# Strassen's seven products for the down multiplications of a fused attention and feed-forward kernel

### Which function is being tuned?

```python
def reference(q, k, v, M_prev, z_prev, beta, moe_w_gate, moe_w_val, moe_w_out, moe2_w_in, moe2_w_out):
    # B, H, S, D = 4, 8, 576, 64: causal softmax attention, mixed by a sigmoid gate per head
    # with a linear memory read: g * phi(q) M / phi(q) z + (1 - g) * softmax(q k^T / 8) v
    x = attention(...)                       # reshaped to [2304 tokens, 512]
    g, val = x @ moe_w_gate, x @ moe_w_val   # [512, 1536] each
    x = (g * sigmoid(g) * val) @ moe_w_out   # [1536, 512]
    h = x @ moe2_w_in                        # [512, 2048]
    g = where(h >= 1, h, where(h <= -1, 0, (h + 1) ** 2 / 4))
    return g @ moe2_w_out                    # [2048, 512], all float32
```

### What does the change do?

Of the 42 (pair, token block) combinations of the down multiplications, the 6 of the first block stay plain and 36 go by Strassen's scheme. Two pairs of hidden tiles make a group. A group has seven products, each in two units of 6 matmuls (two pairs, three matmuls each), so 14 units where two pairs had 16. The weights' quarters and their sums are formed and split once, in 28 steps of the first net (`prep_sums`, `prep_high`, `prep_low`), written to DRAM (`kept_d`) and read back product by product into a buffer with three places (`load_sums`, 1024 float32 values for each of the 128 partitions). The hidden tiles' sums are formed by POOL (`hidden_sum_1` and its fellows) and all seven parts of 384 columns are split by ACT and DVE. Products accumulate in PSUM banks 4 to 7, two banks to an addition by DVE; the up products have banks 0 to 3. The second net's activation is computed by a cap on DVE, a square on ACT and a maximum on DVE, in place of a relu on ACT, a minimum-times-self on DVE and the maximum. The sums of x for the up products are formed in their own place and no longer in the buffer `traw`. Some functions of the same kind, the order of instructions in the engine loops, and the loads' waits are left out below.

```diff
+    PLAIN = NF1 // 2
+    PLAIN_UNITS = 2 * CH
+    PLAIN_END = PLAIN * PLAIN_UNITS
+    SLOT = 7
+    UNITS = 2 * SLOT
+    GROUPS1 = (NSB - 1) * NF1 // 4
+    NGROUP = GROUPS1 + NSB * NF2 // 4
+    NUNIT = PLAIN_END + UNITS * NGROUP
+    NEVAC = NUNIT // 2
+    WGROUPS1, WGROUPS2 = NF1 // 4, NF2 // 4
...
+            hs_h[s], o = place(f"hs_h{s}", [P, SLOT, HALF], F32R, o)
+            hs_r[s], _ = place(f"hs_r{s}", [P, SLOT, HALF], F32, o)
+            hs_l[s], o = place(f"hs_l{s}", [P, SLOT, HALF], F32R, o)
...
+        ws, o = place("ws", [P, 3, 2, 2, 2 * P], F32R, o)
...
+        kept_d = nc.dram_tensor("kept_d", [WGROUPS1 + WGROUPS2, SLOT, P, 2, 2, 2, P], F32, kind="Internal").ap()
...
         def unit_range(u):
-            half, end = UNITS // 2, UNITS * GROUPS1
+            plain = PLAIN_UNITS // 2
+            if u < FIRST + NF1:
+                a = plain * (u - FIRST)
+                return range(max(a, 0), max(a + plain, 0))
+            if u < NF1 + 4:
+                return range(0)
             if u < STEPS1:
-                a = half * (u - FIRST)
-                return range(max(a, 0), max(a + half, 0))
-            if u < STEPS1 + LAG:
-                a, n = half * (STEPS1 - FIRST), half * FIRST // LAG
-                return range(a + n * (u - STEPS1), a + n * (u - STEPS1 + 1))
-            a = end + UNITS * (u - STEPS1 - LAG)
-            return range(a, a + UNITS)
+                g, r = (u - NF1 - 4) // 4, (u - NF1 - 4) % 4
+                at = (0, 4, 7, 11, 14)
+                a = PLAIN_END + UNITS * g
+                return range(a + at[r], a + at[r + 1])
+            first = PLAIN_END + UNITS * (GROUPS1 - 1)
+            a = first + SLOT * (u - STEPS1)
+            return range(max(a - 2, first), a + 5)
...
         def bank_of(u, n):
-            return 3 * (u % 2) + PRODUCTS[n][1]
+            return {0: u % 2, 1: 3, 2: 2}[PRODUCTS[n][1]]
...
+        ORDER = ((1, 0, True), (4, 4, True), (5, 5, False), (6, 3, False), (7, 1, False), (2, 2, True), (3, 6, False))
...
+            def load_sums(s):
+                g, k = s // SLOT, s % SLOT
+                w = weight_group(g)
+                if s >= 3:
+                    sp.wait_ge(dn, PLAIN_END + 2 * (s - 2))
+                sp.wait_ge(kept_ph, stored_of_weights(w))
+                sp.wait_ge(kept_pl, 3 * stored_of_weights(w))
...
+            def load_prep(i):
+                at_least(sp, pw_lo, i)
+                sp.dma_start(pw_r[:, 0:4], w_sums[i].rearrange("p (k n) -> p k n", k=4)).then_inc(ld_pw, 16)
+            def keep_prep_high(i):
+                w, q, c = i // 4, i // 2 % 2, i % 2
+                sp.wait_ge(pw_hi, i + 1)
+                sp.dma_start(kept_d[w, :, :, 0, q, c].rearrange("s p n -> p s n"), pw_h[:].bitcast(F32)).then_inc(kept_ph, 16)
+            def keep_prep_low(i):
+                w, q, c = i // 4, i // 2 % 2, i % 2
+                sp.wait_ge(pw_lo, i + 1)
+                for h in range(2):
+                    sp.dma_start(kept_d[w, 3 * h:3 * h + 3, :, 1, q, c].rearrange("s p n -> p s n"),
+                                 pw_l[:, h, 1, 0].bitcast(F32)).then_inc(kept_pl, 16)
+                sp.dma_start(kept_d[w, 6, :, 1, q, c], pw_7[:].bitcast(F32)).then_inc(kept_pl, 16)
...
+            def hidden_sum_1(t):
+                p = pair_of(t)
+                h = hs_r[p % 3]
+                hidden_ready(t, 0)
+                at_least(pool, dn, slots_free(p, 4))
+                nc.gpsimd.tensor_tensor(h[:, 4], h[:, 1], h[:, 0], ALU.subtract).then_inc(hsum, 1)
+            def hidden_sums_2(t):
+                p = pair_of(t)
+                h = hs_r[p % 3]
+                hidden_ready(t, 1)
+                pool.wait_ge(hsum, 4 * p + 1)
+                nc.gpsimd.tensor_tensor(h[:, 1], h[:, 3], h[:, 1], ALU.subtract).then_inc(hsum, 1)
+                at_least(pool, dn, slots_free(p, 5))
+                nc.gpsimd.tensor_tensor(h[:, 5], h[:, 3], h[:, 4], ALU.subtract).then_inc(hsum, 1)
+            def hidden_sum_4(t):
+                p = pair_of(t)
+                h = hs_r[p % 3]
+                hidden_ready(t, 0)
+                at_least(pool, dn, slots_free(p, 6))
+                pool.wait_ge(hsum, 4 * p + 3)
+                nc.gpsimd.tensor_tensor(h[:, 6], h[:, 2], h[:, 5], ALU.subtract).then_inc(hsum, 1)
...
+            def prep_sums(i):
+                pool.wait_ge(ld_pw, 16 * (i + 1))
+                w = pw_r
+                nc.gpsimd.tensor_tensor(w[:, 4], w[:, 0], w[:, 3], ALU.add).then_inc(pw_sums, 1)
+                nc.gpsimd.tensor_tensor(w[:, 7], w[:, 1], w[:, 0], ALU.subtract).then_inc(pw_sums, 1)
+                pool.wait_ge(pw_sums, 4 * i + 1)
+                nc.gpsimd.tensor_tensor(w[:, 5], w[:, 4], w[:, 1], ALU.subtract).then_inc(pw_sums, 1)
+                pool.wait_ge(pw_sums, 4 * i + 3)
+                nc.gpsimd.tensor_tensor(w[:, 6], w[:, 2], w[:, 5], ALU.subtract).then_inc(pw_sums, 1)
...
+            def high_sums_24(t):
+                p = pair_of(t)
+                act.wait_ge(hsum, 4 * p + 4)
+                nc.scalar.activation(hs_h[p % 3][:, 5:7], hs_r[p % 3][:, 5:7], ACT.Copy).then_inc(hs_hi, 1)
...
+            def low_parts(p, n, first, end, after):
+                s = p % 3
+                dve.wait_ge(hs_hi, 5 * p + n)
+                dve.wait_ge(hsum, 4 * p + after)
+                nc.vector.tensor_tensor(hs_l[s][:, first:end], hs_r[s][:, first:end], hs_h[s][:, first:end].bitcast(F32),
+                                        ALU.subtract).then_inc(hs_lo, 1)
...
+            def cap_half(u, r):
+                v = u - STEPS1
+                if (v, r) == (0, 0):
+                    dve.wait_ge(kept_ph, 16 * PREPS)
+                    dve.wait_ge(kept_pl, 48 * PREPS)
+                if r == 0:
+                    dve.wait_ge(c11_d, u + 1)
+                    dve.wait_ge(c12_d, u + 1)
+                else:
+                    dve.wait_ge(c21_c, v + 1)
+                    dve.wait_ge(c22_d, u + 1)
+                at_least(dve, g_done, 2 * v + r - 1)
+                nc.vector.tensor_scalar(tmp[:, r], hb[:, u % 2, r], 1.0, -1.0, ALU.min, ALU.max).then_inc(capped, 1)
             def g_half(u, r):
-                t = STEPS1 + 2 * (u - STEPS1) + r
-                at_least(dve, s_done, 2 * (u - STEPS1) + r + 1)
-                at_least(dve, dn, UNITS * (t // 2 - 2))
-                nc.vector.tensor_tensor(hid_r[:, t % 6], hb[:, u % 2, r], tmp[:, r], ALU.max).then_inc(g_done, 1)
-            def add_down(n):
-                g, c, t = n // UNITS, n % UNITS // 2, n % 2
-                at_least(dve, dn, n + 1)
-                y, o = x_half(c, group_block(g), t), ps[:, 6 + n % 2, 0:HALF]
-                if first_group(g):
+                v = u - STEPS1
+                p = pair_of(STEPS1 + 2 * v)
+                dve.wait_ge(squared, 2 * v + r + 1)
+                dve.wait_ge(dn, max(slots_free(p, 2 * r), slots_free(p, 2 * r + 1)))
+                dst = hs_r[p % 3][:, 2 * r:2 * r + 2].rearrange("p s n -> p (s n)")
+                nc.vector.tensor_tensor(dst, hb[:, u % 2, r], tmp[:, r], ALU.max).then_inc(g_done, 1)
+            def add_down(m):
+                bank = 4 + 2 * (m % 2)
+                dve.wait_ge(dn, 2 * m + 2)
+                o = ps[:, bank:bank + 2, 0:HALF]
+                if m < PLAIN_END // 2:
+                    c, fresh, back = m % CH, m < CH, CH
+                    y = xy[:, c, 0:SB].rearrange("p (t n) -> p t n", t=2)
+                else:
+                    g, k = (m - PLAIN_END // 2) // SLOT, (m - PLAIN_END // 2) % SLOT
+                    half, quarter = ((0, 0), (1, 1), (0, 1), (0, 1), (1, 1), (0, 0), (1, 0))[k]
+                    at = SB * (group_block(g) % NSB) + HALF * quarter
+                    y = xy[:, 2 * half:2 * half + 2, at:at + HALF]
+                    fresh, back = first_group(g) and k in (0, 1, 2, 6), (2, 4, 6, 1, 3, 5, 7)[k]
+                if fresh:
                     nc.vector.tensor_copy(y, o).then_inc(evac, 1)
-                else:
-                    at_least(dve, evac, n + 1 - UNITS)
+                    return
+                at_least(dve, evac, m - back + 1)
+                if m < NEVAC - 1:
                     nc.vector.tensor_tensor(y, y, o, ALU.add).then_inc(evac, 1)
+                    return
+                for c in range(2):
+                    nc.vector.tensor_tensor(y[:, c], y[:, c], o[:, c], ALU.add).then_inc(evac, 1)
...
-                    mm = three(ps[:, 6 + n % 2, 0:HALF], wd_h[:, s, cols], wd_l[:, s, cols],
-                               hid_h[:, s, half], hid_l[:, s, half], k == 0, k == 1)
+                    mm = three(ps[:, 4 + n % 4, 0:HALF], wd_h[s][:, k, cols], wd_l[s][:, k, cols],
+                               hid_h[s][:, k, half], hid_l[s][:, k, half], k == 0, k == 1)
+                mm.then_inc(dn, 1)
...
+            def down_sums(n):
+                g, k, c = (n - PLAIN_END) // UNITS, (n - PLAIN_END) % UNITS // 2, n % 2
```

(151 more changed lines are left out.)

453 lines of the change are left out of this document (272 added, 181 removed).

### What did one profiled run look like?

How to read it: one execution, slowest core, us unless ns; L and a number is a source line. 1 busy time by engine, 2 the same in 40 slices (tenths; PEclk the granted TensorE clock), 3 DMA queues, 4 the chain that set the end, 5 groups by cost and what they waited for, 6 DMA issues and landing times.

```text
span 967.7 us, 19123 instructions
## 1 busy us (share of the span) xinstructions
PE 959.4 (99%) x6372; PEld 927.0 (96%) x6372; DVE 691.0 (71%) x1369; ACT 458.5 (47%) x940; POOL 338.1 (35%) x385
## 2 busy tenths in 40 slices
PE   8999999999999999999999999999999999999998
PEld 7888888999999999999999999999999999999998
DVE  6888998576767555557555569888887777866766
ACT  6899999554445222233222246545543234432331
POOL 5777895386771000100001058798310010000000
PEclk9999999999999999999999999999999999999999
DMA  7545543797778755555555544757785653638421
GB/s 248 171 150 176 167 156 108 278 347 263 262 243 326 261 221 216 220 209 197 196 198 210 218 149 143 279 211 302 267 297 200 237 209 151 236 128 299 150 96 66
DMA packets 46158, 204.74 MB, mean 212 GB/s; under 512 B 5488, under 2 KB 5872, under 8 KB 46064
## 3 DMA queue, kind: packets, MB, share of 16 engines
q1 hardware_dynamic: 45920, 203.52, 57.7%
q10 hardware_dynamic: 144, 0.00, 0.0%
HBM read 147.33 MB, written 56.17 MB: 210 GB/s over the span
## 4 chain that ended last, share of the span: by engine, by line
PE 95%; DVE 2%; DMA 1%; POOL 1%; issue 1%; ACT 1%; SPq 0%; ACTq 0%; DVEq 0%; POOLq 0%
PE ps L1467 27%; PE ps L1469 26%; PE ps L1468 26%; PE ps L1437 5%; PE ps L1461 5%; PE ps L1408 4%; DMA rbc<-rsums 1%; DVE xt_l L1140 1%; PE ps L1384 0%; DMA rsums<-rrow 0%; PE ps L1418 0%; DVE negs L1079 0%; DVE hid_r L1232 0%; POOL wd_l L729 0%; PE ps L1441 0%
## 5 line engine op out<-in xcount | busy, mean ns | idle before, releaser
L1467 PE MATMUL ps<-xt_h,wu_h 128*128 128x384 f32 x840 | 281.5, 335 | 0.4 <-DVE wu_l L1131 0.2
L1469 PE MATMUL ps<-xt_h,wu_l 128*128 128x384 f32 x840 | 280.7, 334 | 0.0
L1468 PE MATMUL ps<-xt_l,wu_h 128*128 128x384 f32 x840 | 280.7, 334 | 0.0
L1467 PE MATMUL ps<-hid_h,wd_h 128*128 128x384 f32 x672 | 224.9, 335 | 0.7 <-issue 0.6
L1469 PE MATMUL ps<-hid_h,wd_l 128*128 128x384 f32 x672 | 224.5, 334 | 0.0
L1468 PE MATMUL ps<-hid_l,wd_h 128*128 128x384 f32 x672 | 224.5, 334 | 0.0
L1258 DVE TENSOR_TENSOR xy<-xy,ps 128x384 f32<-128x384 f32 x288 | 158.3, 550 | 70.1 <-PE ps L1469 69.7
L935 ACT ACTIVATE hid_h<-hid_r 128x768 fp32r<-128x768 f32 x84 | 70.8, 842 | 205.1 <-DVE hid_r L1232 140.2
L1467 PEld LDWEIGHTS ps<-xt_h,wu_h 128*128 128x128 f32 x840 | 157.7, 188 | 2.5 <-issue 0.8
L1468 PEld LDWEIGHTS ps<-xt_l,wu_h 128*128 128x128 f32 x840 | 157.7, 188 | 0.0
L1469 PEld LDWEIGHTS ps<-xt_h,wu_l 128*128 128x128 f32 x840 | 157.7, 188 | 0.0
(11 more groups left out here) (87 smaller groups left out, 1307.6 us busy)
## 6 DMA issues: line engine op xcount, KB each, us to landing
wu_l<-kept_ul SPq DMA_DIRECT2D x40, 896.0 KB, 7.6
wu_h<-kept_uh SPq DMA_DIRECT2D x40, 896.0 KB, 5.4
kept_uh<-wu_h SPq DMA_DIRECT2D x20, 896.0 KB, 6.0
kept_ul<-wu_l SPq DMA_DIRECT2D x20, 896.0 KB, 7.3
wd_h<-kept_dh SPq DMA_DIRECT2D x28, 512.0 KB, 3.8
wd_l<-kept_dl SPq DMA_DIRECT2D x28, 512.0 KB, 6.2
wu_r<-w_up SPq DMA_DIRECT2D x20, 512.0 KB, 5.2
qk<-qk_in SPq DMA_DIRECT2D x15, 640.0 KB, 5.4
```

The costliest lines, as they stand in the source:

```text
L1467: nc.tensor.matmul(dst, w_hi, v_hi, start=start, stop=False, skip_group_check=onto)
L1468: nc.tensor.matmul(dst, w_hi, v_lo, start=False, stop=False, skip_group_check=onto)
L1469: return nc.tensor.matmul(dst, w_lo, v_hi, start=False, stop=stop, skip_group_check=onto)
```

### How fast was the old version?

| what | value |
|---|---|
| time, median of three runs | 971.48 us |
| span of the profiled execution | 967.7 us |
| PE (TensorE matmul) busy | 959.4 us (99%), 6372 matmuls |
| DVE (VectorE) busy | 691.0 us (71%) |
| ACT (ScalarE) busy | 458.5 us (47%) |
| POOL (GpSimd) busy | 338.1 us (35%) |
| HBM read, written | 147.33 MB, 56.17 MB |
| the chain that ended last | PE 95%, DVE 2%, all others 1% or less each |

### What was predicted before the run?

The prediction took TensorE to set the time, with DVE next: 971.5 us less 37.5 for fewer matmuls, plus 5 for stalls and 2 for the tail, gave 941 us, range 932 to 958.

### Did it help?

New time over old: 1.0304, so slower.

The changed kernel took 1000.89 us (median of four runs, 999.19 to 1002.69), the kernel before 971.95 us beside it. The ratio is 1.0304, with a 95% interval of 1.0281 to 1.0327: slower by 29 us, where 941 us was forecast.

A forecast was written before the change was run, and what follows sets the result against it.

The forecast's parts named there:

- DVE comes close to full: Second net's first block: DVE's load stays or rises by 1 us in a step 1 us shorter, from nine tenths.
- about 5 us: Second net's first block and block changes: some stalls, as a step's last product waits for DVE's c22, about 5 us.
- the tail: Kernel's end: last group's third product waits about 9 us with 6 us of matmuls left, adding 2 us.
- The saving: TensorE's own path: 18 groups lose 12 matmuls each, 216 in all, at 0.1736 us, 37.5 us less.
- nine tenths of a step of 15.6 us: Second net's first block: DVE busy for 17.82 of 20 us before the change, steps 15.6 us long.
- The named risk: Second net's first block: a step's last product waits for DVE's c22, counted within about 5 us of stalls.
- few stalls: Weight loads: 4.5 us behind another load, with about 7 us from a place's release to its use.
- The strongest way to the other side: Second net: DVE and loads both 2 us late in all 24 steps, costing 48 us, 982 us; slower given 0.04.

### Why was the prediction wrong?

The forecast was 941 us; 1000.9 us was measured. In a few words it held that TensorE sets the time, that 216 matmuls fewer save 37.5 us, that DVE comes close to full and costs about 5 us of stalls, that the tail costs 2 us, and that the rest is free.

The main cause: the change made TensorE wait for the engines beside it, 47.5 us in place of 2.6, and it ran TensorE at half clock for 31.1 us in place of none, which cost some 13.5 us. Waits (44.9 us more) and slower matmuls (20.5 us more, 11.6 of them at half clock) are together well over the 37.5 us which the fewer matmuls saved. With the sums of x, POOL's sums of hidden tiles, the making of the weights' sums and all but three of the weights' loads left out together, and the same 216 matmuls fewer, the kernel took 948.9 us.

The saving was right. In that reduced kernel waits (7.0 us over those before) and slightly slower matmuls (7.5 us over) account for most of what it lacks to 971.5 - 37.5 = 934 us.

The step that failed is "about 5 us" of stalls, where 44.9 us more of waits and 20.5 us of slower matmuls were measured. Three things were too small in it or missing from it:

- **What waits on POOL's sums had no price.** The prediction added up DVE's work and took all that the change adds as lying beside TensorE's path. The four sums of hidden tiles per pair, which POOL forms and DVE and ACT wait for, it counted in the tail alone. Leaving them out alone gave 976.0 us, 25 us less than the changed kernel. In the changed kernel DVE stood still for 51.9 us behind these sums (8.5 us of it in the seven steps after the change to the second net), because the low part overwrites the raw part that POOL still has to read; without them it did so for none. Doing the second net's four operations on a tile for which nobody waits gave 984.3 us: about 8 us of the 25 come with POOL's work beside DVE (a 384-column split took 862 ns for 548 in that pair of kernels, 716 in the changed kernel); the other 17 us are left, by subtraction, for the waits for the sums. They are not split further; little of them lies in the first net, whose waits were 13.1 us with the sums and 12.3 without.
- **The sums of x in place had no term of their own.** The 5 us were to hold the block changes too. Put alone into the kernel before, these sums made it 983.9 us, 12.4 us slower, since a sum can be formed only when the block's last product has read the old one; left out of the changed kernel, they gave 11.4 us.
- **The making of the weights' sums was not in the sum either.** Without it the changed kernel took 992.2 us, 8.7 us less: the first net's waits fell by 5.9 us, the later ones rose by 3.6, and half clock fell to 23.9 us. Delaying its stores showed how it is coupled: ACT waited 150.7 us for stores in its own queue, and the kernel took 1054.0 us.

DVE's amount of work is not what was missed. The forecast was nine tenths of a step of 15.6 us, 13.9 us, or 1 us more; it was 14.5 (101.3 us in seven steps), with dearer splits (4.5 us per step, where some 3.7 were counted) and a cheaper cap (0.74 us for 1.27). POOL's amount of work did not grow either: 81.1 us in these steps before, 80.0 after. In the reduced kernel 124 DVE instructions of that block keep DVE busy for 93.9 of 105.3 us, and TensorE runs at 0.179 us per matmul; in the changed kernel 124 take 101.3 of 124.2 us, and it runs at 0.211.

A fourth size was the clock, for which the sum had no term: its 0.1736 us per matmul is the pace at full clock. Stretches at half clock follow waits of about 2 to 4 us, and cost some 13.5 us. By the page "TensorE: Matmul & The Clock Gate" of the Trainium skill (Terms), the penalty is about the throttled time times one minus the share of the clock that is left, here half of it. The trace agrees roughly: half of 31.1 us is 15.6 us, and 13.5 were measured, TensorE having stood still in a part of these stretches.

The named risk, DVE's addition c22 for which the last product of a step waits, was seen rightly and misread. It was TensorE's largest wait (10.0 us), and giving c22 its turn earlier left the time at 1000.7 us, with the wait at the hidden splits instead. It is a backlog, which comes out at whatever TensorE needs next.

The loads were put as "few stalls". TensorE waited 4.8 us for them, and loading the weights' sums only three times gave 994.0 us, 6.9 us less, with no less waiting in all but less half clock (18.5 us). The new plan of PSUM banks was rightly left out of the sum (972.2 us alone on the kernel before). The tail cost 3.0 us of waits, 2.4 more than before, near the 2 us forecast.

The strongest way to the other side, all of the second net's steps late by 2 us, named the right place for two thirds of the waits: 31.4 of 47.5 us lie there, 22.6 of them in its first block, where POOL also splits the up weights; 13.1 us lie in the first net, where only the block changes were forecast (3.2 us of waits there).

The single gains (11, 25, 7 and 9 us) add to 52 us, and together they gave 52.0 us, 1000.9 to 948.9. None of the versions of the changed kernel that compute everything beat the kernel before; the best, with the cap ahead of the first split, took 993.3 us, and by its waits (46.9 us) its gain is in clock, not in waiting.

### What carries over to other kernels?

A saving on a saturated engine is worth what is left after the waits of its neighbours: price the work added to every engine in the block where they are fullest, with the durations that hold when they run side by side, and count each new wait for another engine's result inside a queue that keeps the program's order. Here both engines' amount of work stayed about what it was in that block, and the new waits were what cost. A buffer that is merged with another is a change of order and is priced as one. When moving an instruction up only moves the wait to the next consumer, the queue is late as a whole, and only work or waits taken out of it help.

### What did the runs show of the hardware?

DVE's operations on SBUF became longer while POOL ran, and those that read PSUM did not. DVE's queue in step 41 of the changed kernel (start, length):

```profile
683.09 0.94 DVE L1520 TENSOR_TENSOR xy<-xy,ps 128x768 f32<-128x768 f32 x1
683.96 0.54 DVE L1412 TENSOR_TENSOR hb<-u2s,ps 128x384 f32<-128x384 f32 x1
684.59 1.12 DVE L1490 TENSOR_SCALAR tmp<-hb 128x768 f32<-128x768 f32 x1
685.64 1.49 DVE L1450 TENSOR_TENSOR hs_l<-hs_r,hs_h 128x768 fp32r<-128x768 f32 x1
687.05 1.21 DVE L1330 TENSOR_TENSOR wu_l<-wu_r,wu_h 128x512 fp32r<-128x512 f32 x1
688.18 0.54 DVE L1418 TENSOR_TENSOR hb<-p5s,ps 128x384 f32<-128x384 f32 x1
```

POOL was at work from 683.17 us on, with short breaks. The cap takes 0.55 us where POOL is quiet, 1.12 us here; the split of 768 columns 0.95 us, 1.49 us here; operations with a PSUM operand keep their 0.54 and 0.94 us. Over the second net, 49 additions to `xy` beside a busy POOL took 945 ns and 16 beside a quiet one 947 ns (medians). By the page "SBUF — State Buffer" of the Trainium skill ("SBUF: two separate sides"), DVE operations in a two-port mode and POOL's operations exclude each other for a whole instruction, and so do DVE operations with two SBUF inputs and POOL's operations that read SBUF. The trace agrees with it in kind.

The granted clock is TensorE's upper level (2.4 GHz) or its lower (1.2 GHz). It fell behind the waits of 2.3 and 1.6 us and of 3.1 us in step 36, of 2.5, 2.3 and 2.3 us in steps 37, 39 and 41, of 3.8 us in step 43 and of 2.7 us at the end. At the lower level matmuls started 0.32 us apart (690.2 to 693.1 us). The same waits did not always bring it: steps 37, 39 and 41 have the same waits in the changed kernel and in the one that loads its weights' sums three times; half clock followed all three in the first and only the last in the second. So versions with equal waits differ by up to 5 us.

In every version of the changed kernel, about six groups per step have matmuls of 175 to 185 ns in place of 173, at the same places each time, 0.1 us per step and about 6 us in all. They are there without the sums, the making of weights and all but three of the loads, and absent in the kernel before, also with the new banks. Their cause stays open.
